# Attention scan on VectorE in a blocked layout, heads restacked by DMA, low parts of the expert tiles on GpSimd

### What is the reference?

```python
mag = np.sqrt(a_re * a_re + a_im * a_im)
scale = np.minimum(mag, 0.999) / (mag + 1e-06)
a_re_n, a_im_n = (a_re * scale, a_im * scale)
for t in range(S):
    # per head, state D x D, complex
    new_re = ar * S_re - ai * S_im
    new_im = ar * S_im + ai * S_re
    S_re, S_im = (new_re + einsum('bhd,bhe->bhde', k_t, v_t), new_im)
    y_t = einsum('bhd,bhde->bhe', q_t, S_re)
# first expert layer: 384 -> 2048 -> 384
h = x @ w_in
g = np.where(h >= 1, h, np.where(h <= -1, 0.0, (h + 1) ** 2 / 4))
x = g @ w_out
# second expert layer: 384 -> 1536 -> 384
xn = x / sqrt(mean(x * x) + 1e-6) * rms_g
g = xn @ w_gate; silu = g / (1 + exp(-g))
out = (silu * (xn @ w_val)) @ w_out2
```

### What does the change do?

The scan works on VectorE alone, on all three channel tiles, in blocks of 8 tokens: 7 stages, 4 levels within a chunk, a carry from chunk to chunk, and an application to the rows. Tokens of a chunk are placed so that the same position of all 16 blocks is contiguous, on the host, and the output is put back there. q and k are multiplied with channels on partitions. 20 DMA transfers per chunk (`sp_restack`) put real and imaginary rows of each head below each other in `ring`; only the products of k are transposed on TensorE (`KR`, `KI`). The next chunk's q and k are loaded into the same tile when the restack of this one has landed. `g_lo` is subtracted on GpSimd, except in the last step. GpSimd does no more of the scan. `y1_sb` has two buffers, and the weight stage is a tile of its own with four slots.

```diff
-BLK = 12
-NB = GT // BLK
+LEN = 8
+NBL = CH // LEN
+G = KT * NCH
+USE_A = {3: [("A0", 0)], 5: [("ST", 0)], 6: [("KI", 1)], 7: [("A0", 1)], 9: [("ST", 1)], 10: [("KI", 2)],
+         11: [("A0", 2)], 13: [("ST", 2)]}
+USE_B = {1: [("KR", 0), ("KI", 0)], 3: [("A1", 0)], 4: [("Y", 0)], 5: [("KR", 1)], 6: [("YT", 0)], 7: [("A1", 1)],
+         8: [("Y", 1)], 9: [("KR", 2)], 10: [("YT", 1)], 11: [("A1", 2)], 12: [("Y", 2)], 13: [("YT", 2)]}
+LEVELS = [1, 2, 4, 8]
+PROD_SLOT = {0: 0, 4: 1, 8: 2}
+FRONT = {0: [("stage", 1)], 1: [("stage", 2)], 2: [("stage", 4)], 3: [("stage", 6)], 4: [("level", 1)],
+         5: [("level", 4)], 6: [("carry", 0), ("carry", 1)], 7: [("apply", 0)], 8: [("apply", 1)], 9: [("apply", 2)],
+         11: [("power", 0)], 14: [("invert", 0)]}
+BACK = {1: [("stage", 3)], 2: [("stage", 5)], 3: [("stage", 7)], 4: [("level", 2)], 5: [("level", 8)],
+        6: [("carry", 2)], 9: [("rows", 0)], 14: [("invert", 1)]}
+ROWS = [(k, max(0, h * D - k * P), h, max(0, k * P - h * D), min((h + 1) * D, (k + 1) * P) - max(h * D, k * P))
+        for k in range(KT) for h in range(H) if min((h + 1) * D, (k + 1) * P) > max(h * D, k * P)]
+N_RESTACK = 2 * len(ROWS)
...
+        def sp_qk_load(sp, s, par, c):
+            n = s * NCH + c
+            if not (isinstance(s, int) and s == 0 and c == 0):
+                before = (s, par, c - 1) if c > 0 else (s - 1, 1 - par, NCH - 1)
+                cp = (before[1] * NCH + before[2]) % 2
+
+                sp_wait(sp, ring_loaded[cp], 16 * N_RESTACK * ring_count(*before), passed)
+                sp_wait(sp, use_done, before[0] * NU + USE_AT[("KI", before[2])] + 1, passed)
+            sp.dma_start(qkc[:, 1:4:2, :, :].rearrange("p z k t -> p z (k t)"),
+                         qkP[bass.ds(n, 1), :, :, :].rearrange("o z p f -> p (o z) f")).then_inc(qk_loaded, 16)
...
+        def sp_restack(sp, s, par, c):
+            cp = (par * NCH + c) % 2
+            sp_wait(sp, prod_done, s * NCH + c + 1, passed)
...
+            for comp in range(2):
+                for k, p0, h, d0, n in ROWS:
+                    sp.dma_start(ring[comp * D + d0:comp * D + d0 + n, cp, :, h, :],
+                                 qkc[p0:p0 + n, comp::2, k, :]).then_inc(ring_loaded[cp], 16)
...
+        def low_part(ops, eng, s, i):
+            eng.wait_ge(g_hi_done, s * NF1 + i + 1)
+            ops.tensor_tensor(g_lo[:, i % LAG, :], ramp[:, i % LAG, :], g_hi[:, i % LAG, :].bitcast(F32),
+                              ALU.subtract).then_inc(g_lo_done, 1)
+
+        def pool_step(pool, moe, att, scan, nxt, par):
             if fast and att is None:
                 cut_up_lo(nc.gpsimd, pool, 0, N_UP_POOL)
                 second.pool_sum(pool, 0)
+            else:
+                for i in range(NF1):
+                    low_part(nc.gpsimd, pool, moe, i)
...
+        def dve_products(dve, s, par, c):
+
+            cut = slice(c * CH, (c + 1) * CH)
+            q, k = qkc[:, 1, :, :], qkc[:, 3, :, :]
+            dve.wait_ge(qk_loaded, 16 * (s * NCH + c + 1))
+            if c == 0:
+                dve.wait_ge(run_link[par], (sequence(s, par) + 1) * NCHAIN[par])
+            nc.vector.tensor_tensor(k, k, ip[par][:, 1, :, cut], ALU.mult).then_inc(scaled, 1)
+            nc.vector.tensor_tensor(qkc[:, 0:2, :, :], wide(q, 1, 2), xp[par][:, :, :, cut], ALU.mult)\
+              .then_inc(scaled, 1)
+            dve.wait_ge(scaled, 2 * (s * NCH + c) + 2)
+            nc.vector.tensor_tensor(qkc[:, 2:4, :, :], wide(k, 1, 2), xp[par][:, :, :, cut], ALU.mult)\
+              .then_inc(prod_done, 1)
...
+        def cmul(dve, link, at, src, dst, fac, t, w):
+
+            nc.vector.tensor_tensor(t, src, fac[0], ALU.mult).then_inc(link, 1)
+            nc.vector.tensor_tensor(w, src, fac[1], ALU.mult).then_inc(link, 1)
+            dve.wait_ge(link, at + 2)
+            nc.vector.tensor_tensor(dst[:, 0], t[:, 0], w[:, 1], ALU.subtract).then_inc(link, 1)
+            nc.vector.tensor_tensor(dst[:, 1], t[:, 1], w[:, 0], ALU.add).then_inc(link, 1)
+            dve.wait_ge(link, at + 4)
...
+            elif kind == "stage":
+                if j == 1:
+                    dve.wait_ge(link, base + K_NORM)
+                dst = rows[:, :, :, j, :] if j < LEN - 1 else total[:, :, :, 1:]
+                cmul(dve, link, base + K_NORM + 4 * (j - 1), rows[:, :, :, j, :], dst,
+                     [wide(rows[:, c, :, j - 1, :], 1, 2) for c in range(2)], *spares([G, NBL]))
...
-            if kind in ("PRE", "PIM", "INV"):
...
+            if kind in ("KR", "KI"):
+                if kind == "KR":
+                    pe.wait_ge(prod_done, s * NCH + c + 1)
                 for k in range(KT):
...
+                    last = nc.tensor.transpose(b[:, k * P:(k + 1) * P], qkc[:, 2 if kind == "KR" else 3, k, :],
+                                               ident[:, :])
...
             elif kind in ("A0", "A1"):
...
+                if kind == "A0":
+                    pe.wait_ge(ring_loaded[cp], 16 * N_RESTACK * ring_count(s, par, c))
```

More of the change, by code:

```diff
@@ L47 @@
 SAFE_POWER = 1e-18
[L58 to L70, removed]
+LAG = 3
+USE_A = {3: [("A0", 0)], 5: [("ST", 0)], 6: [("KI", 1)], 7: [("A0", 1)], 9: [("ST", 1)], 10: [("KI", 2)],
+         11: [("A0", 2)], 13: [("ST", 2)]}
@@ L71 @@
+USE_B = {1: [("KR", 0), ("KI", 0)], 3: [("A1", 0)], 4: [("Y", 0)], 5: [("KR", 1)], 6: [("YT", 0)], 7: [("A1", 1)],
+         8: [("Y", 1)], 9: [("KR", 2)], 10: [("YT", 1)], 11: [("A1", 2)], 12: [("Y", 2)], 13: [("YT", 2)]}
+USES = [u for i in range(NF1) for u in USE_A.get(i, []) + USE_B.get(i, [])]
 NU = len(USES)
+assert NU == 7 * NCH and NU % 3 == 0
 USE_AT = {u: n for n, u in enumerate(USES)}
-ON_DVE = ("PRE", "PIM", "INV", "A0", "A1", "ST", "YT")
-ON_ACT = ("QT0", "QT1", "KT0", "KT1", "Y", "YT")
@@ L75 @@
[L75 to L80, removed]
-ND, NA = len(DVE_AT), len(ACT_AT)
[L83 to L86, removed]
+ON_DVE = ("A0", "A1", "ST", "YT")
+ON_ACT = ("KR", "KI", "Y", "YT")
+DVE_AT = {u: n for n, u in enumerate([u for u in USES if u[0] in ON_DVE])}
@@ new lines @@
+NEXT_FRONT = {11: [("sum", 0)], 13: [("scale", 0)], 14: [("scale", 2)]}
+NEXT_BACK = {13: [("scale", 1)], 15: [("normalise", 0)]}
+POWER_SLOT, ROOT_SLOT, LOG_SLOT, EXP_SLOT = 10, 11, 12, 13
+ALL_PIECES = ([("stage", j) for j in range(1, LEN)] + [("level", d) for d in LEVELS]
+              + [("carry", m) for m in range(NCH)] + [("apply", 0), ("apply", 1), ("apply", 2), ("rows", 0)])
+K_NORM = 4
+K_LEVELS = K_NORM + 4 * (LEN - 1)
+K_CARRY = K_LEVELS + 4 * len(LEVELS)
+K_APPLY = K_CARRY + 4 * NCH
@@ L95 @@
 LAST_SQUARE, LAST_ROOT = 10, 12
[L97 to L122, removed]
+FIRST_CUTS = 8
+LATE_CUTS = {0: (8, 10), 2: (10, 12), 4: (12, 14), 6: (14, 16)}
+N_CONST = 6
 def wait(eng, sem, value):
@@ L260, in first_phase @@
             up_stage = over.enter_context(nc.sbuf_tensor(f"{tag}_up_stage", [P, 3, 2 * GT], F32))
+        with ExitStack() as over:
+            y1_sb = []
+            for i in range(2):
+                y1_sb.append(over.enter_context(nc.sbuf_tensor(f"{tag}_y1_sb{i}", [P, KT, GT], F32)))
+                over.enter_context(nc.sbuf_tensor(f"{tag}_y1_gap{i}", [P, KT, GT], F32))
         x_hi, x_lo = zip(*[(sb(f"x_hi{i}", [P, KT, GT], F32R), sb(f"x_lo{i}", [P, KT, GT], F32R))
                            for i in range(2)])
-        work = sb("work", [P, LAG + KT, GT])
-        ramp, y1_sb = work[:, 0:LAG, :], work[:, LAG:, :]
+        with ExitStack() as over:
+            stage = over.enter_context(nc.sbuf_tensor(f"{tag}_stage", [P, 4, 2 * GT], F32))
+        ramp = sb("ramp", [P, LAG, GT])
         g_hi, g_lo = sb("g_hi", [P, LAG, GT], F32R), sb("g_lo", [P, LAG, GT], F32R)
@@ L286, in first_phase @@
         if fast:
-            xp, ip, tmp, tok, qp, kraw, kp = [own[n] for n in ("xp", "ip", "tmp", "tok", "qp", "kraw", "kp")]
-            qT, kT, at = [own[n] for n in ("qT", "kT", "at")]
+            xp, ip, qkc, ring, kp, at, prod, ysb = [own[n] for n in ("xp", "ip", "qkc", "ring", "kp", "at", "prod",
+                                                                     "ysb")]
             with ExitStack() as over:
                 mem["rinv"] = over.enter_context(nc.sbuf_tensor("s_rinv", [P, GT], F32))
+                mem["ones"] = over.enter_context(nc.sbuf_tensor("s_ones", [P, P], F32))
             state = sb("state", [P, E])
-            ident, mask = sb("ident", [P, P]), sb("mask", [P, P])
+            mask = sb("mask", [P, CH])
+            ident = sb("ident", [P, P])
+            total, into = sb("total", [P, 2, G, NBL + 1]), sb("into", [P, 2, G, NBL + 1])
+            v_sb = sb("v_sb", [P, 2, E])
             safe = sb("safe", [P, KT + 1])
@@ L448, in pool_step, with ring_count @@
-        def pool_step(pool, moe, att, scan, par):
-            if scan is not None:
-                for i in range(NF1):
-                    pool_scan_slot(pool, scan, par, i)
+                sp_wait(sp, prod_done, (s - 1) * NCH, passed)
```

(211 more changed lines are left out.)

477 lines of the change are left out of this document (161 added, 316 removed).

### What did one profiled run look like?

The page is one execution under the profiler, slowest core; times in us unless marked ns, Lnnn a source line. Parts: engine busy times, 40 slices in busy tenths (PEclk is TensorE's granted clock), DMA queues, the critical chain, the costliest instruction groups (busy, mean ns, idle before and its releaser), DMA issues.

```text
span 1359.6 us, 19500 instructions
## 1 busy us (share of the span) xinstructions
PE 1174.3 (86%) x7058; PEld 1140.4 (84%) x7058; DVE 765.6 (56%) x1366; ACT 566.8 (42%) x919; POOL 409.7 (30%) x658
## 2 busy tenths in 40 slices
PE   0027899899899898998999998899999999999997
PEld 0026798888889888888988997799999999999997
DVE  5996379588488698497696333453233332332421
ACT  6224344634535635535635435543333233232321
POOL 4775156266066084084172005300000000000000
PEclk9995698898898998988987999899999999999999
DMA  4022101101101002002000004310110101000000
GB/s 174 0 81 69 55 18 51 38 19 53 37 19 53 36 19 69 19 19 71 35 19 35 19 1 143 120 35 1 36 35 0 35 0 35 35 0 18 1 18 19
DMA packets 18436, 52.22 MB, mean 38 GB/s; under 512 B 1714, under 2 KB 7858, under 8 KB 18354
## 3 DMA queue, kind: packets, MB, share of 16 engines
q1 hardware_dynamic: 17202, 46.41, 10.5%
q10 hardware_dynamic: 1152, 4.72, 0.9%
HBM read 41.68 MB, written 9.44 MB: 38 GB/s over the span
## 4 chain that ended last, share of the span: by engine, by line
PE 59%; DVE 24%; issue 7%; ACT 6%; DMA 1%; DVEq 1%; POOL 0%; ACTq 0%; SPq 0%
PE f_acc L1233 11%; PE att L1252 11%; PE f_up L1252 11%; PE f_acc L855 8%; PE f_up L844 7%; DVE f_tmp L426 4%; DVE f_tmp L427 4%; DVE f_xp L430 2%; DVE f_g_lo L647 2%; PE att L813 2%; PE att L823 2%; DVE f_xp L429 2%; PE att L827 2%; PE att L821 2%; DVE f_work L642 1%
## 5 line engine op out<-in xcount | busy, mean ns | idle before, releaser
L855 PE MATMUL f_acc<-f_g_hi,f_wo_hi 128*128 128x384 f32 x384 | 158.4, 413 | 36.1 <-DVE f_g_lo L647 35.5
L1214 DVE TENSOR_TENSOR f_work<-f_work,att 128x384 f32<-128x384 f32 x96 | 53.2, 554 | 223.7 <-PE att L1252 198.4
L479 ACT ACTIVATE f_g_hi<-f_work 128x384 fp32r<-128x384 f32 x128 | 66.6, 521 | 227.1 <-DVE f_work L642 226.1
L855 PE MATMUL f_acc<-f_g_lo,f_wo_hi 128*128 128x384 f32 x384 | 138.2, 360 | 0.0
L855 PE MATMUL f_acc<-f_g_hi,f_wo_lo 128*128 128x384 f32 x384 | 138.1, 360 | 0.0
L844 PE MATMUL f_up<-f_x_hi,f_wi_hi 128*128 128x384 f32 x384 | 136.2, 355 | 1.4 <-DVE f_work L642 1.4
L844 PE MATMUL f_up<-f_x_lo,f_wi_hi 128*128 128x384 f32 x384 | 133.0, 346 | 0.0
L844 PE MATMUL f_up<-f_x_hi,f_wi_lo 128*128 128x384 f32 x384 | 132.6, 345 | 0.0
L647 DVE TENSOR_TENSOR f_g_lo<-f_work,f_g_hi 128x384 fp32r<-128x384 f32 x128 | 105.8, 826 | 45.8 <-ACT f_g_hi L479 43.0
L855 PEld LDWEIGHTS f_acc<-f_g_hi,f_wo_hi 128*128 128x128 f32 x384 | 79.5, 207 | 45.5 <-DVE f_g_lo L647 44.8
L1153 POOL TENSOR_TENSOR s_sq<-s_sq 128x384 f32<-128x384 f32 x8 | 8.1, 1013 | 362.3 <-ACT s_sq L1161 362.3
(11 more groups left out here) (126 smaller groups left out, 3080.8 us busy)
## 6 DMA issues: line engine op xcount, KB each, us to landing
f_tok<-qkv SPq DMA_DIRECT2D x24, 576.0 KB, 3.7
f_xp<-aT SPq DMA_DIRECT2D x16, 576.0 KB, 4.9
y<-f_work ACTq DMA_DIRECT2D x8, 576.0 KB, 2.8
s_y_in<-y SPq DMA_DIRECT2D x8, 576.0 KB, 4.1
outT<-s_out_sb SPq DMA_DIRECT2D x8, 576.0 KB, 3.0
f_work<-w_in SPq DMA_DIRECT2D x8, 384.0 KB, 3.2
f_work<-w_out SPq DMA_DIRECT2D x8, 384.0 KB, 3.2
f_up_stage<-w_gate SPq DMA_DIRECT2D x6, 384.0 KB, 3.4
```

What stands on the lines that cost most here:

```text
L479: nc.scalar.activation(g_hi[:, i % LAG, :], ramp[:, i % LAG, :], ACT.Copy).then_inc(g_hi_done, 1)
L855: last = nc.tensor.matmul(acc[k][:, :], w[:, i, k * P:(k + 1) * P], x[:, i % LAG, :], start=(i == 0 and w is wo_hi and x is g_hi), stop=(i ...
L1214: nc.vector.tensor_tensor(silu[:, i % LAG, :], silu[:, i % LAG, :], ps_val[i % 2][:, :], ALU.mult)\
```

### How fast was the old version?

| | |
|---|---|
| median of 3 runs | 1360.11 us (1355.99 to 1362.7) |
| the profiled execution, its span | 1361.14 us, 1359.6 us |
| TensorE matmul busy | 1174.3 us (86%) |
| VectorE busy | 765.6 us (56%) |
| ScalarE busy | 566.8 us (42%) |
| GpSimd busy | 409.7 us (30%) |
| granted TensorE clock, mean | 0.94 |
| GpSimd, 128x384 addition in the second phase (L1153) | 1013 ns each |
| `f_tok<-qkv` load, issue to landing | 3.7 us median |

### What was predicted before the run?

No engine full by itself; scan pieces on in-order VectorE cost about 12 us per step, and the restack would bind slightly. Savings of 90 (six scan steps), 8 and about 17 us: 1360 - 115 = 1245 us, range 1200 to 1295.

### Faster or slower?

The kernel now needs 8.3% more time.

The changed kernel takes 1470.85 us (1470.26 to 1471.67), the kernel before 1358.14 us on the same chip. The ratio is 1.0825, with a 95% interval of 1.0793 to 1.0858. The forecast was 1245 us.

The account below looks back on a forecast made before the run.

Parts of the forecast that it names:

- a step with a scan: First expert phase with attention and next scan woven in: about 96 us now, forecast about 82, six steps saving 90 us.
- the room for the restack: Per chunk in the first expert phase: products, restack and next load some 20 us, four slots about 20; binds slightly.
- The price of a transfer: Restack on one queue: 20 transfers per chunk at 0.35 us of issue, 7 to 10 us, then about 3.5 to land.
- The way to the other side: Restack transfers cost 1 us or more, chains over 35 us, VectorE waits, kernel near 1385 us; slower had chance 0.05.
- VectorE's load: In a step with a scan: 72.45 us busy falls to about 62 us, some 68 with GpSimd contending.
- the scan's own operations: On VectorE in a step with a scan: the new scan costs some 38 us against about 40 before.
- The step with attention alone: The first-phase step without a scan, about 84 us now, was to save 8 us.
- The second phase: The last 463 us of the kernel: nothing changes.
- a gain from fewer waits behind VectorE: In steps with a scan: about 12 us per step are the price of scan pieces on the in-order VectorE.
- The start: Beginning of the kernel, 155 us now, was to save about 17 us.
- The low parts on GpSimd: In first-phase steps: sixteen operations of about 1 us on GpSimd, hidden by a lag of three slots.

### Why was the prediction wrong?

**Main cause.** The change moves the head layout from transposes on TensorE to 20 DMA transfers per chunk (the restack), all issued from one queue. They start 0.64 us apart, 12.8 us per chunk, and a transfer lands 2.0 us after it starts, so that a chunk's restack is complete some 14.5 us after VectorE's products. TensorE, which runs its list in order, reaches the first product that reads it 4.5, 8.0 and 11.3 us after VectorE's products in the three chunks of a step. It stands still for 10.0, 6.6 and 3.2 us, 19.9 us together, and after each wait runs at 1.2 GHz for a few microseconds (granted clock 0.50, a product every 0.32 us in place of 0.17). That turned a forecast gain into a loss. With the same bytes in 3 transfers per chunk (rows in the wrong heads, so this leaves out the right placing) the kernel took 1298.49 us in place of 1470.85, and a step with a scan 87.7 in place of 110 us; with 8 transfers and even the pieces of 512 bytes unchanged it took 1320.12 us. In the six steps with a scan the 3 transfers save 134.5 us: 103 us of TensorE's standing still and 31 us of its busy time, at a granted clock of 0.94 in place of 0.86.

**The step that failed: the room for the restack.** The forecast set a chunk's whole chain (products, 7 to 10 us of issue, landing, the next load) at some 20 us, against 20 us that four slots would give, and so put the wait near nothing. The total came out: from the start of a chunk's products to the landing of the next chunk's load it took 20.6 and 20.4 us in one step, and VectorE never waited for that load. But four slots are the way from one chunk's products to the next chunk's. TensorE needs the restack three slots after the products, without the next load, and the forecast did not set that wait against its room.
- The room was 4.5 to 11.3 us. It is least in the first chunk, since the first three slots of a step have no second expert product. By the forecast's mean slot of 5 us it would have been 15 us in each chunk.
- The price of a transfer was read from a load that stood alone, 0.35 us. In the changed kernel a load that stands alone still takes 0.34 to 0.40 us, and one right behind another transfer 0.47 to 0.59 us. A restack transfer holds the queue for 0.60 us, and the next starts 0.64 us after it. Standing in a row does not explain that: the first of a group, after 40 us without an issue, took 0.62 us. The restack moves from SBUF to SBUF and the load from HBM; whether that or the form of the transfer makes the difference was not tried. The trace before had a warning that 0.35 us is not a fixed price, two loads at its start:

```profile
0.91 0.97 SPq L336 DMA_DIRECT2D f_xp<-aT  x2
```

- Even at the forecast's price a wait would have been left. With 8 transfers the issue took 5.17 us, less than 7 to 10, and TensorE still waited about 2.6 us for the first restack of a step.

**The way to the other side was named, but the loss came by another.** It had a transfer cost 1 us or more, a chain of over 35 us, VectorE waiting for it in order, and the kernel at 1385 us. The transfer cost 0.64 us, the chain was 20 us long, and VectorE never waited for the next load. Steps of 100 us and more did come (110 us), and the kernel was slower than that path's, at 1471 us, but by TensorE's wait for the restack and the slow clock behind it, which were in neither sum.

**What was right.** VectorE's load: 62 to 68 us forecast, 63.95 measured in a step. By line, the scan's own operations came to 41.5 us a step on VectorE before, for two of the three tiles, and to 43.6 us after for all three, where the forecast had about 40 and 38. The step with attention alone: 76 us forecast, 77 us once the restack was out of the way (100 with it). The second phase: unchanged.

**What is left without the restack.** With 3 transfers the kernel is still 53 us above the forecast of 1245 us. A step with a scan was forecast at 82 us and took 87.7, some 34 us in six steps. In one of them TensorE waits 4.1 us for a low part of GpSimd, 1.36 us long against 1.0 supposed. The six steps are 62 us shorter than before the change. Of that, 58 us lie in TensorE's busy time (19 transposes of 25 per chunk are gone, and the granted clock is 0.94 in place of 0.91) and 4 us in its idle time. So of a gain from fewer waits behind VectorE little is to be seen. The last step, 69 us before, takes 74 us with 20 and with 3 transfers; that was not in the forecast, and its cause is open.

**The start** was forecast 17 us shorter and was 16 us longer, 171.6 against 155.5 us to the first expert product. With 3 transfers it was 154.0 us: so the restack takes the 16 us, and nearly nothing of the gain was there. Even then TensorE waited 12.1 us for the first restack. VectorE's products were ready at 78.7 us, but the queue was busy with weight loads and issued the restack at 86.0 us. Whether that hides the gain was not tried.

**The low parts on GpSimd** are no reason for the loss. Put back on VectorE beside 20 transfers the kernel took 1473.24 us, the same; beside 3 transfers it took 1341.29 against 1298.49 us. They are worth 43 us there, and the restack hid all of it. In the six steps with a scan 38 of 45 us are busy time of TensorE, for the same products at a granted clock of 0.87 in place of 0.94, and 7 us are idle time. Why the clock is lower is not shown.

The Trainium skill, page "DMA: Bandwidth & Descriptors", section "Issuing engines are not separate DMA queues", says that the time on the issuing engine is usually small beside the transfer itself. Here the measurement decides otherwise: a restack transfer holds the queue for 0.60 us of the 2.0 us from its start to its landing, and twenty hold it for 12.8 us. Whether issuing half of them from another engine would help was not tried.

### What carries over to other kernels?

Replacing compute by many small DMA transfers trades an engine's time for a queue's time. Count the transfers, and take their price from transfers of the same kind, not from a load that happens to be in the trace. Then compare their time with the slots that really lie between the producer and the first consumer in order, the thin slots at a step's start among them; the distance to the next round of the same producer is another, longer room. When an in-order TensorE waits, add the slow clock behind the wait to the sum. A gain can be there and be hidden by one wait: test each part of a change with that wait taken away.

### What did the runs show of the hardware?

- The time on the issuing queue went with the number of transfers and not with their size: one every 0.64 us for up to 48 partitions, 0.65 us for 96 partitions with the same 512-byte pieces, 0.64 us (1.92 us for three) for 96 partitions with longer pieces. The first after 40 us without an issue took 0.62 us. On the same queue a load from HBM took 0.34 to 0.40 us alone and 0.47 to 0.59 us right behind another transfer.
- From a transfer's start to its landing it took 2.0 us for 48 KB, 2.2 us with 8 and 3.5 us with 3 transfers per chunk.
- After a wait of 10.0 us TensorE's granted clock was 0.50 for 4.4 us, and 1.00 after that.
- The same subtraction of 128x384 took 1.36 us on GpSimd and 0.64 us on VectorE (both with 3 transfers), and the kernel with the slower one was 43 us faster. TensorE's granted clock in the steps with a scan was 0.94 with it and 0.87 with the other.
